# Attention and two expert layers on one core: fp32 products for two query blocks, and three reorderings

**Profile.** The page is one execution under the profiler, slowest core; times in us unless marked ns, Lnnn a source line. Parts: engine busy times, 40 slices in busy tenths (PEclk is TensorE's granted clock), DMA queues, the critical chain, the costliest instruction groups (busy, mean ns, idle before and its releaser), DMA issues.

```text
span 861.8 us, 13820 instructions
## 1 busy us (share of the span) xinstructions
PE 839.3 (97%) x5050; PEld 785.3 (91%) x5051; DVE 418.9 (49%) x1002; ACT 398.5 (46%) x915; POOL 363.4 (42%) x366
## 2 busy tenths in 40 slices
PE   7899999999999999999999999999999999999996
PEld 5788888888999999999999999999998998998985
DVE  5778888887654544444545445455535210211201
ACT  5677787777665534534444544443332111111221
POOL 6666788885665311102201111074411492010285
PEclk9999999999999999999999999999999999999998
DMA  6467788883200211021021022342223354213041
GB/s 203 151 204 236 234 259 265 256 257 98 56 1 1 90 39 56 31 96 36 24 101 56 29 101 65 113 141 65 66 97 99 109 170 136 67 55 123 24 137 42
DMA packets 66334, 94.58 MB, mean 110 GB/s; under 512 B 6662, under 2 KB 42502, under 8 KB 66256
## 3 DMA queue, kind: packets, MB, share of 16 engines
q1 hardware_dynamic: 58016, 78.84, 30.0%
q10 hardware_dynamic: 6480, 10.03, 3.3%
q0 software_dynamic: 1760, 4.72, 1.5%
HBM read 69.82 MB, written 24.27 MB: 109 GB/s over the span
## 4 chain that ended last, share of the span: by engine, by line
PE 80%; DVE 8%; ACT 6%; issue 5%; DMA 1%; POOL 0%; SPq 0%; DVEq 0%; POOLq 0%; ACTq 0%
PE psum L1467 24%; PE psum L1468 24%; PE psum L1469 24%; DVE pr L1063 3%; ACT pth L828 3%; ACT pr L818 2%; DVE ptl L1085 2%; PE psum L1421 2%; PE psum L1394 2%; PE psum L1438 1%; DVE rden L1069 1%; PE psum L1550 1%; DVE xl L1106 1%; PE psum L1534 0%; PE psum L1535 0%
## 5 line engine op out<-in xcount | busy, mean ns | idle before, releaser
L1467 PE MATMUL psum<-xh,winh 128*128 128x384 f32 x384 | 129.1, 336 | 0.0
L1467 PE MATMUL psum<-gh,wouth 128*128 128x384 f32 x384 | 128.3, 334 | 0.2 <-issue 0.2
L1469 PE MATMUL psum<-xh,winl 128*128 128x384 f32 x384 | 128.4, 334 | 0.0
L1468 PE MATMUL psum<-xl,winh 128*128 128x384 f32 x384 | 128.4, 334 | 0.0
L1469 PE MATMUL psum<-gh,woutl 128*128 128x384 f32 x384 | 128.3, 334 | 0.0
L1468 PE MATMUL psum<-gl,wouth 128*128 128x384 f32 x384 | 128.3, 334 | 0.0
L852 ACT ACTIVATE hpos<-psum,minus 128x384 f32<-128x384 f32 x96 | 55.9, 583 | 141.4 <-DVE hclip L1111 141.1
L1116 DVE TENSOR_TENSOR g<-hpos,hsq 128x384 f32<-128x384 f32 x96 | 65.6, 683 | 109.2 <-ACT hsq L854 109.2
L818 ACT ACTIVATE pr<-pr,mmin 128x64 f32<-128x64 f32 (+2 forms) x144 | 81.5, 566 | 47.8 <-DVE mmin L1063 47.7
L649 POOL TENSOR_TENSOR xst<-xst 128x384 f32<-128x384 f32 x24 | 24.6, 1025 | 176.5 <-DMA xst<-rinv_d 176.3
L1217 DVE SCALAR_TENSOR_TENSOR hl<-psum,hh 128x384 fp32r<-128x384 f32 x48 | 26.7, 557 | 139.5 <-ACT hh L905 139.5
(11 more groups left out here) (230 smaller groups left out, 1900.6 us busy)
## 6 DMA issues: line engine op xcount, KB each, us to landing
praw<-moe_w SPq DMA_DIRECT2D x48, 256.0 KB, 2.7
qraw<-q SPq DMA_DIRECT2D x15, 576.0 KB, 5.5
vraw<-vk SPq DMA_DIRECT2D x16, 320.0 KB, 3.1
xh<-yh_d SPq DMA_DIRECT2D x20, 256.0 KB, 4.1
xl<-yl_d SPq DMA_DIRECT2D x20, 256.0 KB, 4.6
kraw<-k SPq DMA_DIRECT2D x16, 288.0 KB, 4.4
c<-cum_d SPq DMA_DIRECT2D x32, 144.0 KB, 4.1
xa_d<-xo SPq DMA_DIRECT2D x16, 288.0 KB, 3.7
```

The lines of the kernel that those rows point to most:

```text
L1467: nc.tensor.matmul(psum_at, ah, bh, start=start, stop=False)
L1468: nc.tensor.matmul(psum_at, ah, bl, start=False, stop=False)
L1469: return nc.tensor.matmul(psum_at, al, bh, start=False, stop=stop)
```

**Timings so far.**

| | us |
|---|---|
| time, median of 3 (lowest to highest) | 860.91 (859.67 to 863.25) |
| the profiled execution: time, span | 863.97, 861.8 |
| TensorE matmul busy, of the span | 839.3 (97%) |
| VectorE busy | 418.9 (49%) |
| ScalarE busy | 398.5 (46%) |
| GpSimd busy | 363.4 (42%) |

**Task.**

```python
# q, k, v: (4, 8, 576, 64); f: (4, 8, 576), clipped to at most 1
scores = scale * np.matmul(q, k.transpose(0, 1, 3, 2))
log_f = np.log(np.clip(f, 0.0001, 1.0))
cum = np.cumsum(log_f, axis=-1)
decay = cum[:, :, :, None] - cum[:, :, None, :]
causal = np.triu(np.ones((S, S), dtype=bool), k=1)
scores = np.where(causal, -1000000000.0, scores + decay)
scores = scores - np.max(scores, axis=-1, keepdims=True)
attn = np.exp(scores)
attn = attn / (np.sum(attn, axis=-1, keepdims=True) + 1e-09)
x = np.matmul(attn, v)                       # -> (2304, 512)
h = x @ w_in                                 # 512 -> 2048
g = np.where(h >= 1, h, np.where(h <= -1, 0.0, (h + 1) ** 2 / 4))
y = g @ w_out                                # 2048 -> 512
# then: each row of y goes to the one of 8 experts whose normalised embedding is nearest,
# out = gate * (relu(y @ w1[e]) @ w2[e])
```

**Change tried.** The first two query blocks of each pair (`RAW = 2`) are multiplied in fp32 in one product, from tiles of their own (`qf`, `kf`) loaded by `load_first`; the split parts of q hold 7 blocks. At the start the broadcast of pair 0's gates is issued ahead of pair 1's keys, its second half from ScalarE's queue, and pair 1's queries move to SyncE's queue; ScalarE does one throwaway square root ahead of its first cast. GpSimd splits v of pair 0 between k and q of pair 1. On ScalarE the casts of fills 2 and 3 stand ahead of block 8's exponential.

```diff
--- before.py
+++ after.py
@@ -78,6 +78,9 @@
 
     POOL_HIGH = 4
     EARLY = 2
+    CASTS_FIRST = 5
+
+    RAW = 2
 
     def split_at(c):
         return (4, 7, 10, 13) if c > 0 else ()
@@ -188,11 +191,13 @@
         fctx.close()
 
         actx = ExitStack()
-        qh = sb("qh", [P, 2, NB, P], F32R, actx)
-        ql = sb("ql", [P, 2, NB, P], F32R, actx)
+        qf = sb("qf", [P, 2, RAW, P], F32, actx)
+        kf = sb("kf", [P, 2, RAW * D], F32, actx)
+        qh = sb("qh", [P, 2, NB - RAW, P], F32R, actx)
+        ql = sb("ql", [P, 2, NB - RAW, P], F32R, actx)
         kh = sb("kh", [P, 2, S], F32R, actx)
         kl = sb("kl", [P, 2, S], F32R, actx)
-        qraw = sb("qraw", [P, NB, P], F32, actx)
+        qraw = sb("qraw", [P, NB - RAW, P], F32, actx)
         kraw = sb("kraw", [P, S], F32, actx)
         c8 = sb("c8", [P, 2, S], F32, actx)
         pr = sb("pr", [P, at_tile(NB)], F32, actx)
@@ -267,6 +272,7 @@
         const_step = sem("const_step"); const_ok = sem("const_ok"); zero_ok = sem("zero_ok")
         q_in = sem("q_in"); q1_in = sem("q1_in"); k_in = sem("k_in"); v_in = sem("v_in")
         c_in = [sem(f"c_in{n}") for n in range(2)]
+        first_in = [sem(f"first_in{n}") for n in range(2)]
         w_in_s = sem("w_in_s"); wo_in_s = sem("wo_in_s")
         q_h = sem("q_h"); q_l = sem("q_l"); k_h = sem("k_h"); k_l = sem("k_l")
         scored = sem("scored"); lowest = sem("lowest"); exped = sem("exped")
@@ -387,7 +393,14 @@
             def load_q(p):
                 if p >= 2:
                     sp.wait_ge(q_l, 1 if p == 2 else p)
-                sp.dma_start(qraw[:], q[p]).then_inc(q_in, 16)
+                sp.dma_start(qraw[:], q[p, :, RAW:NB, :]).then_inc(q_in, 16)
+
+
+            def load_first(p):
+                if p >= 2:
+                    sp.wait_ge(scored, NB * (p - 2) + RAW)
+                sp.dma_start(kf[:, p % 2, :], k[p, :, 0:RAW * D]).then_inc(first_in[p % 2], 16)
+                sp.dma_start(qf[:, p % 2], q[p, :, 0:RAW, :]).then_inc(first_in[p % 2], 16)
 
             def load_v(p):
                 if p >= 1:
@@ -397,7 +410,8 @@
             def load_c(p):
                 if p >= 2:
                     sp.wait_ge(lowest, NB * (p - 1))
-                for h in range(2):
+
+                for h in range(2 if p else 1):
                     sp.dma_start(c8[h * D:(h + 1) * D, p % 2, :],
                                  cum_d[2 * p + h:2 * p + h + 1, :].to_broadcast([D, S])).then_inc(c_in[p % 2], 16)
 
@@ -431,16 +445,20 @@
                                  rinv_d[2 * k + h:2 * k + h + 1, cols].to_broadcast([D, CH])).then_inc(x_in, 16)
 
             sp.dma_start(fr, f_h).then_inc(f_in, 16)
+            load_first(0)
             load_k(0)
             load_q(0)
             sp.dma_start(emb, expert_emb).then_inc(emb_in, 16)
             sp.dma_start(tau_sb[:], tau.unsqueeze(0).to_broadcast([P, 1])).then_inc(emb_in, 16)
             sp.wait_ge(cum_ok, 1)
             sp.dma_start(cum_d, fc).then_inc(cum_out, 16)
-            load_k(1)
             sp.wait_ge(cum_out, 16)
             load_c(0)
+            load_k(1)
             load_v(0)
+            sp.dma_start(xst[:].rearrange("p a c -> p (a c)")[:, 0:(NB - RAW) * P],
+                         q[1, :, RAW:NB, :].rearrange("p i r -> p (i r)")).then_inc(q1_in, 16)
+            load_first(1)
             load_c(1)
             load_k(2)
             load_q(2)
@@ -452,6 +470,7 @@
                 if i == 4 and 0 <= p - 2:
                     store_r(p - 2)
                 if i == 5 and p < PAIRS - 2:
+                    load_first(p + 2)
                     if p >= 1:
                         load_k(p + 2)
                         load_q(p + 2)
@@ -579,7 +598,7 @@
                                     pattern=[[-1, P]], channel_multiplier=1).then_inc(const_step, 1)
 
 
-            def split_qk(p):
+            def split_k(p):
                 par = p % 2
                 pool.wait_ge(k_in, 16 * (p + 1))
                 if p == 1:
@@ -590,7 +609,12 @@
                 pool.wait_ge(k_h, p + 1)
                 nc.gpsimd.tensor_tensor(kl[:, par, :], kraw[:], kh[:, par, :].bitcast(F32),
                                         ALU.subtract).then_inc(k_l, 1)
-                raw = xst[:].rearrange("p a c -> p (a c)").rearrange("p (i r) -> p i r", r=P) if p == 1 else qraw[:]
+
+            def split_q(p):
+                par = p % 2
+                raw = qraw[:]
+                if p == 1:
+                    raw = xst[:].rearrange("p a c -> p (a c)")[:, 0:(NB - RAW) * P].rearrange("p (i r) -> p i r", r=P)
                 if p == 1:
                     pool.wait_ge(q1_in, 16)
                 else:
@@ -620,8 +644,9 @@
             for i in range(0, NB, 2):
                 x = nc.gpsimd.memset(pr[:, at_tile(i) + keys(i):at_tile(i) + keys(i) + D], 0.0)
             x.then_inc(zero_ok, 1)
-            split_qk(1)
+            split_k(1)
             split_v(0)
+            split_q(1)
 
             for tile, value in ((ones, 1.0), (half, 0.5), (minus, -1.0), (every, 1.0)):
                 nc.gpsimd.memset(tile[:], value)
@@ -641,7 +666,8 @@
                                    allow_small_or_imprecise_dtypes=True)
             x.then_inc(counts_ok, 1)
 
-            split_qk(2)
+            split_k(2)
+            split_q(2)
             split_v(1)
 
             def combine_x(n):
@@ -665,7 +691,8 @@
 
             for p in range(2, PAIRS):
                 if p >= 3:
-                    split_qk(p)
+                    split_k(p)
+                    split_q(p)
                 split_v(p)
                 if p - 1 in X_LOADED:
                     combine_x(X_LOADED.index(p - 1))
@@ -801,11 +828,14 @@
             act.sem_inc(p_h, CR)
             act.wait_ge(clip_ok, 1)
             nc.scalar.activation(fl, fr, ACT.Ln).then_inc(log_ok, 1)
+
+            nc.scalar.activation(rsum[0:HEADS, 0, 0:1], fr[:, 0:1], ACT.Sqrt)
             act.wait_ge(k_in, 16)
             nc.scalar.copy(kh[:, 0, :], kraw[:]).then_inc(k_h, 1)
-            act.dma_start(xst[:].rearrange("p a c -> p (a c)"), q[1].rearrange("p i r -> p (i r)")).then_inc(q1_in, 16)
             act.wait_ge(q_in, 16)
             nc.scalar.copy(qh[:, 0], qraw[:]).then_inc(q_h, 1)
+            act.wait_ge(cum_out, 16)
+            act.dma_start(c8[D:P, 0, :], cum_d[1:2, :].to_broadcast([D, S])).then_inc(c_in[0], 16)
             act.wait_ge(esq_ok, 1)
             nc.scalar.activation(norm_e[:, 1:2], norm_e[:, 0:1], ACT.Sqrt).then_inc(eroot_ok, 1)
 
@@ -854,12 +884,15 @@
                 nc.scalar.activation(hsq[:], hclip[:], ACT.Square, bias=half[:, 0:1], scale=0.5).then_inc(squared, 1)
 
             for n in range(-AHEAD, STEPS + 1):
-                if 0 <= n + 2 < STEPS:
+
+                p, i = tile_of(n - 1)
+                if i != CASTS_FIRST and 0 <= n + 2 < STEPS:
                     exp(n + 2)
-                p, i = tile_of(n - 1)
                 if 0 <= n - 1 < STEPS:
                     for k in fills_of(i):
                         high(p, k)
+                if i == CASTS_FIRST and 0 <= n + 2 < STEPS:
+                    exp(n + 2)
                 p, i = tile_of(n)
                 if i == 8 and 0 <= p < PAIRS:
                     copy_early(p)
@@ -1382,6 +1415,8 @@
                 p, i = tile_of(n)
                 w = keys(i)
                 if i == 0:
+                    pe.wait_ge(first_in[p % 2], 32 * (p // 2 + 1))
+                if i == RAW:
                     pe.wait_ge(k_l, p + 1)
                     pe.wait_ge(q_l, p + 1)
                 last = 10 * p + i + (i == NB - 1) - 4
@@ -1389,14 +1424,16 @@
                     pe.wait_ge(lowest, NB * (last // 10) + min(last % 10, NB - 1) + 1)
                 bank = (10 * p + i) % 4
                 passes = ((qh, kh), (qh, kl), (ql, kh))
-                if i < NB - 1:
+                if i < RAW:
+                    nc.tensor.matmul(psum[:, bank, 0:w], qf[:, p % 2, i, :], kf[:, p % 2, 0:w], start=True, stop=False)
+                elif i < NB - 1:
                     for a, (q_, k_) in enumerate(passes):
-                        nc.tensor.matmul(psum[:, bank, 0:w], q_[:, p % 2, i, :], k_[:, p % 2, 0:w],
+                        nc.tensor.matmul(psum[:, bank, 0:w], q_[:, p % 2, i - RAW, :], k_[:, p % 2, 0:w],
                                          start=a == 0, stop=False)
                 else:
                     for j in range(2):
                         for a, (q_, k_) in enumerate(passes):
-                            nc.tensor.matmul(psum[:, bank + j, 0:w // 2], q_[:, p % 2, i, :],
+                            nc.tensor.matmul(psum[:, bank + j, 0:w // 2], q_[:, p % 2, i - RAW, :],
                                              k_[:, p % 2, j * (w // 2):(j + 1) * (w // 2)],
                                              start=a == 0, stop=j == 0 and a == 2)
                 if i in MASK_LATER and n + 1 < STEPS:
```

**Effect.** New time over old: 0.9937, so faster.

The changed kernel takes 857.01 us (median of 7 runs, 856.79 to 857.35) against 863.14 us for the kernel before (median of 7, 859.67 to 864.07): 6.1 us less, a ratio of 0.9937 with a 95% interval of 0.9918 to 0.9956. The kernel before spreads over 4.4 us from one execution to the next, the changed one over 0.6 us; the profiled execution of before, 863.97 us, lies at the top of that spread, so its trace shows 7.0 us of difference and the medians 6.1.

The account below looks back on a forecast made before the run. TensorE was taken as nearly the limit in the attention stage, up to about 200 us, and full behind it. The terms 3.2 + 1 + 1.2 + 1 = 6.4 us took 860.9 to 854.5 us, range 849.5 to 860.

Parts of the forecast that it names:

- The fp32 products: Attention stage, TensorE: blocks 0 and 1 save some 0.1 us each, 3.2 us over 16 pairs if TensorE is the limit.
- The casts: ScalarE, fills 2 and 3: casting ahead of block 8's exponential brings 0 to 0.2 us a pair, 1 us in all.
- The feared loss of 8 us: Attention stage: block 8's later exponential delays the next fills' casts 0.5 us a pair, giving 865 us; slower overall: 0.07.
- The broadcast: Start: VectorE idles 2.52 us for the gates' broadcast; issuing it first over two queues brings 1.2 us.
- The addition to the row sum: Pair 0, VectorE: it takes 2.49 us beside GpSimd's 2.65 us subtraction; GpSimd's new order moves that, bringing 1 us.

**Why the prediction was right, and where its sum was not.**

The forecast was 6.4 us less, from 860.9 to 854.5 us, range 849.5 to 860, as a sum of four terms. Measured were 857.01 us, inside the range, and 6.1 us less than before. That 6.1 lies so near to 6.4 is in part luck: the kernel before was drawn at 860.91 us before the change and at 863.14 us beside it; against the first draw the change is worth 3.9 us, against all 65 executions (median 862.45 us) 5.4 us. Of the four terms only the first had its cause right, at less than half its size, and the largest effect was in none of them.

The main cause: the fp32 products and the changes of the start pay together, while the pipeline fills, and hardly or not at all alone. With each of the three parts in or out (the fp32 products; the casts ahead of the exponential; the start, that is its loads, square root and GpSimd's order), the medians of 4 to 65 executions are (us):

| | start as before | start changed |
|---|---|---|
| neither products nor cast order | 862.45 | 864.43 |
| cast order | 860.46 | 862.53 |
| fp32 products | 861.68 | 858.48 |
| fp32 products and cast order | 860.21 | 857.01 |

The start's changes cost 2.0 and 2.1 us without the fp32 products and bring 3.2 and 3.2 us with them. The products bring 0.8 and 0.3 us with the start as before and 6.0 and 5.5 with it changed. The cast order brings 1.5 to 2.0 us in each of the four. From block 8 of pair 15 to the end all 14 traces take 653.3 to 653.8 us, so the cells may be compared. What joins the first two stands in the traces: the changed start has GpSimd split v ahead of pair 1's queries, and TensorE then waits for these queries, 4.06 us with the start's changes alone and 4.46 us with start and cast order, unless the first two blocks need no split. That this wait is the whole of the difference isn't shown: the start's changes without GpSimd's order and without the products were not run. By the start of the masking of block 8, the two traces of before and after differ by 5.2 us at pair 1 (34.97 and 29.81 us) and by 1.8 us more in the fourteen pairs behind it; the traced execution of before took 863.97 us, 1.5 more than the median of all, so the first figure is high by an estimated 1.5 us.

**The fp32 products, forecast 3.2 us of TensorE: mis-sized by more than half, and their second effect was missed.** The step was "0.1 us for each of two blocks, 0.2 a pair, 3.2 in 16 pairs if TensorE is the limit". The products are indeed 0.09 and 0.11 us shorter, and the regular period fell from 12.35 to 12.25 us, by the products alone, whatever the order of the casts. Only block 0 pays: with block 1 back in three passes the period stayed at 12.25 us, and TensorE's waits for the subtraction went from 28 (7.6 us) to 14 (4.8 us). Between the transposes of fills 2 and 3 and those of fill 4 stands a fixed 2.13 us of transposing, casting and subtracting, in the kernel before (73.03 to 75.16 us) as in the changed one, and block 1's product lies inside it, so less work there is more waiting. The period's 0.10 us is 1.4 us over 14 pairs. The proof from the other side: with the transposes put ahead of block 0's product, so that this product too lies inside, the period fell to 12.04 us and the kernel took 854.82 us.
The missed effect is larger. Blocks 0 and 1 in fp32 need nothing that GpSimd prepares. With everything of the change but the products, TensorE waited 4.46 us for the split of pair 1's queries and the kernel took 862.53 us, 5.5 more than the changed kernel.

**The casts, forecast 1 us as 0 to 0.2 us a pair: the size was somewhat low, the place was wrong.** In the steady stage the order brings nothing: the period is 12.35 us with and without it in the kernel before, 12.25 with and without it in the changed one. It works once. In pair 0 the transposes are done well before the exponential of block 8 is, and the casts moved ahead of it start 1.45 us sooner (18.05 against 19.50 us). With the casts put behind again the kernel took 858.48 us, 1.5 more. The feared loss of 8 us, casts of the next fills pushed back by the late exponential, did not come.

**The broadcast, forecast 1.2 us: the term as priced did not show in the time.** It lands 1.35 us sooner in the trace. But with the keys ahead of it again and one queue, and all else kept, the kernel took 856.71 us, the same as changed; 0.96 us of the landing was lost and 0.85 us was left at pair 1 in a profiled execution that ran 1.1 us slower than its siblings. The start's changes as a whole are worth 3.2 us (860.21 us without them). With GpSimd's order alone put back the kernel took 858.09 us, but its four executions lie between 857.49 and 860.01, and the traced one was late before that order could reach TensorE. How the 3.2 us divide between GpSimd's order, the square root and the queries' queue stays open.

**The addition to the row sum, forecast 1 us by GpSimd's new order: the stall and about its price are real, the cause of its end was named wrong.** It went from 2.49 to 0.92 us, and TensorE's wait for the subtraction behind it from 1.89 to 0.41 us, 1.5 us less. The two go together: where the addition took 2.49, 1.73 and 1.40 us, this wait was 1.89, 1.13 and 0.80 us, and where it took 0.92 us or less it was at most 0.41. But with GpSimd's order put back in the changed kernel the addition took 0.41 us, and with the cast order as the only change to the kernel before 0.84. It is the earlier arrival of the addition that helps: it is then issued beside or just ahead of a short copy of GpSimd and not beside the long subtraction, and ends when GpSimd's instruction ends. With another form of the addition in the kernel before it took 0.23 us and pair 1 came 2.6 us sooner, but by missing the subtraction by 0.07 us and not by its form.

**The clock, not in the forecast.** From the first masking to block 8 of pair 0 it takes 6.57 to 6.59 us in six traces without a low clock in between, 7.15 to 7.23 in five with a low stretch of about four microseconds (granted clock near 0.57 in it), and 8.28 to 8.64 in three with one about twice as long. The kernel before had one such stretch in pair 0 and a second at 28 to 32 us, behind the stretch in which TensorE was busy 3.12 of 6 us; the changed one had none. So in these traces a fall of the clock goes with 0.6 to 2 us more than the wait before it. Whether it falls is in part chance. Both kernels begin with the same 22 throwaway products on TensorE at 2.87 us, and these take 6.30 to 7.71 us from one trace to another; the later they end, the shorter is the wait for a gates' broadcast that lands at the same time. The changed kernel's trace, with 7.65 us, has no such wait; in four runs whose TensorE does the same up to there, these products took 6.45 to 7.16 us and the wait was 0.41 to 1.33 us. That most of the kernel before's scatter (859.67 to 864.07 us against 856.79 to 857.35) is of this kind is likely, but the runs that were only timed have no trace to show it.

**What to carry to other kernels.**

Shortening an instruction in a pipelined loop pays only if it lies outside the stretch that a chain of other engines fixes; ask of each product which wait comes next on its engine, and if there is one, move other work into it (here 2.2 us more by swapping two items of TensorE's list). Price the filling of the pipeline apart from the steady stage: there an order that brings nothing later can bring more than a microsecond, and two parts of a change that bring 0.8 us and cost 2.0 us singly can bring 4.0 us together. Trace more than one execution of a kernel whose time scatters before a difference of a microsecond at the start is believed.

**What the runs showed of the hardware.**

VectorE's addition over 128 x 9 elements in SBUF, 0.17 us when nothing is in the way, ends in pair 0 of every one of the 14 traces within 0.04 us of the GpSimd instruction that it meets, for instance at 25.79 against 25.77, 26.26 against 26.24, 24.96 against 24.93, 23.79 against 23.77, 22.09 against 22.06 and 28.03 against 28.00 us. The form with two SBUF operands stands as well (48.79 against 48.79 us). In the changed kernel's regular pairs the addition starts as one GpSimd instruction gives way to the next (at 45.48 us, when GpSimd's copy starts too) and takes 0.17 us. VectorE's maskings and subtractions, which read PSUM, run beside GpSimd at their usual lengths (in the kernel before 0.69 us for a subtraction of 512 columns at 83.78 us with GpSimd idle, and 0.69 at 91.06 beside its 2.67 us subtraction). Nor does every small operation in SBUF stand: the reciprocal over the same 128 x 9 elements took 0.20 us at 90.14 us beside GpSimd's copy of 89.87 to 91.03. The Trainium skill, "SBUF — State Buffer", section "SBUF: two separate sides", has this rule: the pair of ports that VectorE and GpSimd share is an exclusive lock, held for the whole instruction by whichever starts first, and it names VectorE's operations in a two-port mode or, against a GpSimd operation that reads SBUF, those with two SBUF inputs. By that rule the form with two SBUF inputs stalls, the addition with one does if it runs in a two-port mode, and one whose second input comes from PSUM does not; the traces agree, though no run here shows the mode.

TensorE's clock fell in 12 of the 14 traces somewhere in the first 33 us, in each after a stretch in which TensorE had been idle for part of the time. In pair 0 it fell behind the wait for the gates' broadcast in the eight traces in which that wait was 1.12 to 2.55 us, and in none of the six in which it was 0.81 us or less. But a wait of 1.19 us that ended at 18.35 us, with the transposes of fills 2 and 3 and the casts of fills 4 and 5 first as well, was not followed by a fall, so the length of one wait doesn't settle it. Nor do waits at one place act alike: in the changed kernel 0.91 and 0.69 us of waiting around 19 us did not bring the clock down; in the one with the casts put behind again, which had also waited 0.81 us for the broadcast, 0.91 and 0.63 us at the same place were followed by a granted clock of 0.58.
